# Attention and two feed-forward layers on one core: the first batch's operations each in a fine step of its own, with doubled raw, value and probability buffers

## The edit

1. The first stretch now has 1042 steps in place of 44, and a table for each kind of operation gives each pair's operation its own step. In this stretch an engine has at most one or two operations in a step, so the tables fix each engine's order freely. Pairs 0 to 4 and the beginning of pair 5 are in the tables.
2. While pairs 0 to 3 run, `q_raw`, `k_raw`, `vm_raw` and `vm` have two buffers, and `prob` has a second one that pairs 0 and 2 use. They lie in space that the feed-forward layer uses later. The waits for free buffers follow.
3. SP: pair 1's and pair 2's loads come at the start, the loads of the first six weight units after the second pair's `qn_raw`.
4. The first stretch ends later in the attention: pair 4 has done a seventh turn and its first part, pair 5 the scores of tiles 4 and 3. The four splits of x for chunk 0 are spread over the stretch.
5. In the woven stretch attention runs further ahead of the feed-forward units, and the order of kinds within a step changes: ACT does tanh, x_half, pt_hi, g_hi and then exps (before: exps ahead of g_hi); POOL does g_lo before the scaling of `prob`. Scores of tile 4 come one step earlier. Idle steps lie elsewhere.

The amounts of computation are the same. `load_qn` and its waits (for phi_sum and phi_z of the pair before) are unchanged; `qn_raw` and `z_row` stay single.

```diff
-FIRST = STEPS * ALONE + 8
+FIRST = 1042
+WOVEN_FROM = FIRST - 11
...
-SCORES = {0: 4, 1: 3, 3: 2, 5: 1}
+SCORES_AT = steps([[0, 10, 119, 145], [183, 247, 312, 340], [387, 414, 445, 509], [574, 592, 640, 701], [757, 827,
+                     879, 934], [1002, 1039, 1043, 1045]], [-1, 1, 3, 5])
...
+PHI_EXP_AT = steps([[], [230], [325], [504], [641], [829]], [-4])
...
-        prob, at = place("prob", [P, p_at(TAIL, 1), P], F32, at)
+        t, at = place("prob0", [P, p_at(TAIL, 1), P], F32, at)
+        prob = [t, place("prob1", [P, p_at(TAIL, 1), P], F32, x_at)[0]]
...
+        q_raw = [t, place("q_raw1", [P, TQ + P], F32, th_at)[0]]
+        k_raw = [t, place("k_raw1", [P, S], F32, th_at + 4 * (TQ + P))[0]]
+        vm_raw = [t, place("vm_raw1", [P, NV, D], F32, g_at)[0]]
+        vm = [t, place("vm1", [P, NV, 2, D], F32R, g_at + 4 * NG * CH)[0]]
...
+        def raw_free(p):
+            return max(p - 1, 0) if p < BATCH else BATCH - 1 if p == BATCH else p
...
             def load_qk(p):
-                if p:
-                    sp.wait_ge(k_split, p)
-                    sp.wait_ge(q_split, p)
+                if raw_free(p):
+                    sp.wait_ge(k_split, raw_free(p))
+                    sp.wait_ge(q_split, raw_free(p))
...
             load_qn(0)
-            sp.wait_ge(vm_zeroed, 1)
+            load_qk(1)
             load_v(0)
-            load_qk(1)
-            for unit in range(NW):
-                load_w(unit)
+            load_v(1)
+            load_qk(2)
             for s in range(LASTSTEP):
+                if s == 145:
+                    for unit in range(NW):
+                        load_w(unit)
```

More of the change, by code:

```diff
@@ new lines, with steps @@
+LAST_UNIT = {(4, 0): 2, (3, 0): 3, (3, 1): 4, (2, 0): 5, (2, 1): 6, (1, 0): 8, (1, 1): 8, (0, 0): 9, (0, 1): 9}
+PARTS = [0, 1, 2, 3]
+PARTS_NEED = [7, 7, 9, 9]
+def steps(early, later):
+    at = {}
+    for p in range(NP):
+        for n, s in enumerate(early[p] if p < len(early) else [WOVEN_FROM + STEPS * (p - BATCH) + x for x in later]):
+            at.setdefault(s, []).append((p, n))
+    return at
+WOVEN_FROM = FIRST - 11
+SCORES_AT = steps([[0, 10, 119, 145], [183, 247, 312, 340], [387, 414, 445, 509], [574, 592, 640, 701], [757, 827,
+                     879, 934], [1002, 1039, 1043, 1045]], [-1, 1, 3, 5])
@@ L125, in exps_of @@
[L125 to L143, removed]
@@ L462, in w_loads, with stores @@
             return 16 * (unit // NW + 1)
+        def stores(unit):
+            return 16 * sum(x % NW == unit % NW and is_split(x) for x in range(unit + 1))
         def y_place(m, at, n):
@@ L650, in _ @@
                 w = woven(s - 1)
+                for i, e in NORMS_AT.get(s, ()):
+                    normalise(i, e)
+                for i, _ in PHI_Z_AT.get(s, ()):
+                    phi_times_z(i)
+                for i, _ in PHI_LAST_AT.get(s, ()):
+                    phi_last(i)
+                for i, part in V_LOW_AT.get(s, ()):
+                    v_low(i, part)
+                if first_pass(s, W_LOW_EARLY) is not None and MLP[first_pass(s, W_LOW_EARLY) % NM][0] == "H":
+                    w_low(first_pass(s, W_LOW_EARLY))
@@ L684, in _ @@
-                if pair_at(s, 4, 1):
-                    q_low(pair_at(s, 4, 1))
+                for i, _ in PHI_Z_AT.get(s, ()):
+                    phi_times_z(i)
+                for i, _ in PHI_LAST_AT.get(s, ()):
+                    phi_last(i)
+                for i, part in V_LOW_AT.get(s, ()):
+                    v_low(i, part)
+                if first_pass(s, W_LOW_EARLY) is not None and MLP[first_pass(s, W_LOW_EARLY) % NM][0] == "H":
+                    w_low(first_pass(s, W_LOW_EARLY))
@@ L980, in unit_lo @@
[L980 to L989 removed]
+                dve.wait_ge(exp_done, len(EXPS) * i + EXPS_AFTER[t])
@@ new lines, in sums, with unit_lo @@
+                dve.tensor_scalar(inv_sum[i % 2][:, c], row_sum[i % 2][:, c], 1e-9, None, ALU.add).then_inc(eps_done, 1)
+                dve.wait_ge(eps_done, tile_place(i, t) + 1)
+                dve.reciprocal(inv_sum[i % 2][:, c], inv_sum[i % 2][:, c]).then_inc(inv_done, 1)
+            def unit_lo(i, u):
+                unit = UNITS[u]
+                dve.wait_ge(pt_hi_done, unit_place_of(i, u) + 1)
+                dst, n = unit_place(pt_lo, unit)
+                hi, _ = unit_place(pt_hi, unit)
+                dve.tensor_tensor(dst, unit_source(bank[turn_bank(i, u)], unit, n), hi.bitcast(F32), ALU.subtract)\
+                    .then_inc(pt_lo_done, 1)
@@ L1319, in values @@
                     for pt in (pt_hi, pt_lo):
-                        mm = pe.matmul(out[:, (t - first) * D:n], vm[:, 2 * j + h].rearrange("p s d -> p (s d)"),
+                        mm = pe.matmul(bank[VALUE_BANKS[h]][:, (t - first) * D:(end - first) * D],
+                                       vm[v_buffer(p)][:, 2 * j + h].rearrange("p s d -> p (s d)"),
                                        pt[:, h, PT_STEP * j + t:PT_STEP * j + end], start=False,
@@ L1378, in mlp @@
                 slots = [h_index(c, 4 * g + k) % NG for k in range(4)]
-                back(unit, unit_bank(unit), [g_hi[:, x] for x in slots], [g_lo[:, x] for x in slots],
+                back(unit, unit_bank(unit)[:, 0:CH], [g_hi[:, x] for x in slots], [g_lo[:, x] for x in slots],
                      h_index(c, 4 * g + 3) + 1)
```

759 lines of the change are left out of this document (394 added, 365 removed), and 15 rows, old and new, of tables (EXPS_AT, HIGHS_AT, LOWS_AT, NORMS_AT).

## The program it belongs to

```python
scores = scale * q @ k.T                       # B, H, S, D = 4, 8, 576, 64; causal mask
a = exp(scores - max) ; a /= a.sum + 1e-9 ; local = a @ v
q_p = phi(q)                                   # phi(x) = where(x > 0, x, exp(x) - 1) + 1
mem_out = (q_p @ M_prev) / (q_p @ z_prev + 1e-6)
x = g * mem_out + (1 - g) * local              # g = sigmoid(beta), per head
x: [B*S, H*D] = [2304, 512]
h = x @ w_in ; x = (h * sigmoid(h)) @ w_out    # 512 -> 2048 -> 512
h = x @ w2_in ; solu = h * softmax(h)          # 512 -> 1024
out = (layernorm(solu) * g_ln) @ w2_out        # 1024 -> 512
```

## The kernel as it stood

| | before |
|---|---|
| median of 3 runs | 875.06 us (874.63 to 880.2) |
| the profiled execution | 880.67 us, of which span 878.8 us |
| granted TensorE clock, mean | 0.967 |
| busy: PE, DVE, ACT, POOL | 94%, 60%, 46%, 37% |
| chain that ended last: PE | 78% of the span |

### One profiled run, no edit

The page is one execution under the profiler, slowest core; times in us unless marked ns, Lnnn a source line. Parts: engine busy times, 40 slices in busy tenths (PEclk is TensorE's granted clock), DMA queues, the critical chain, the costliest instruction groups (busy, mean ns, idle before and its releaser), DMA issues.

```text
span 878.8 us, 13106 instructions
## 1 busy us (share of the span) xinstructions
PE 830.0 (94%) x4576; PEld 704.0 (80%) x4576; DVE 523.1 (60%) x1003; ACT 405.0 (46%) x897; POOL 328.0 (37%) x350
## 2 busy tenths in 40 slices
PE   3977799999899999999999999999999999999998
PEld 2655678877788888878888879999998888888886
DVE  4777665677675575675475543154426666666764
ACT  3676666666656555555655434334121222222222
POOL 3667647586545444544544324133120000000000
PEclk8788779999999999999999999999999999999999
DMA  6222237666675455455444337433300000000001
GB/s 174 60 81 63 57 122 237 217 217 194 226 253 171 141 186 169 142 167 170 153 151 158 122 130 307 138 121 120 130 15 4 22 24 24 24 24 24 24 13 37
DMA packets 67480, 105.63 MB, mean 120 GB/s; under 512 B 29024, under 2 KB 40288, under 8 KB 67168
## 3 DMA queue, kind: packets, MB, share of 16 engines
q1 hardware_dynamic: 67120, 104.85, 37.3%
q10 hardware_dynamic: 304, 0.05, 0.0%
HBM read 83.38 MB, written 21.50 MB: 119 GB/s over the span
## 4 chain that ended last, share of the span: by engine, by line
PE 78%; DVE 6%; DMA 4%; ACT 4%; POOL 3%; SPq 2%; issue 2%; ACTq 0%
PE banks L1355 20%; PE banks L1343 19%; PE banks L1413 11%; PE banks L1482 11%; PE banks L1292 5%; PE banks L1320 4%; PE banks L1249 2%; DMA wr_raw<-in_w_out 2%; PE banks L1471 2%; DVE pt_lo L984 1%; DVE neg_max L970 1%; PE banks L1254 1%; SPq L493 1%; DMA z_row<-in_z_prev 1%; ACT prob L715 1%
## 5 line engine op out<-in xcount | busy, mean ns | idle before, releaser
L1355 PE MATMUL banks<-g_hi,wr 128*128 128x512 f32 (+1 forms) x640 | 198.7, 378 | 3.3 <-POOL g_lo L641 2.1
L624 POOL TENSOR_SCALAR prob<-prob,inv_sum,gate_all 128x576 f32<-128x576 f32 (+2 forms) x144 | 96.3, 680 | 111.3 <-DVE inv_sum L978 111.3
L1355 PEld LDWEIGHTS banks<-g_hi,wr 128*128 128x128 f32 x640 | 119.2, 189 | 19.5 <-issue 4.8
L1343 PE MATMUL banks<-xc_hi,wr 128*128 128x512 f32 x384 | 130.2, 405 | 0.8 <-DVE x_t L1029 0.8
L1355 PE MATMUL banks<-g_lo,wr 128*128 128x512 f32 (+1 forms) x320 | 118.1, 369 | 0.0
L984 DVE TENSOR_TENSOR pt_lo<-banks,pt_hi 128x512 fp32r<-128x512 f32 x144 | 83.3, 586 | 45.6 <-ACT pt_hi L721 44.8
L715 ACT ACTIVATE prob<-banks,neg_max 128x576 f32<-128x576 f32 (+2 forms) x144 | 78.3, 548 | 33.3 <-DVE neg_max L970 28.9
L641 POOL TENSOR_TENSOR g_lo<-gu,g_hi 128x512 fp32r<-128x512 f32 x48 | 61.9, 1290 | 82.9 <-ACT g_hi L761 82.9
L721 ACT ACTIVATE pt_hi<-banks 128x512 fp32r<-128x512 f32 x144 | 74.6, 520 | 36.3 <-PE banks L1292 33.7
L697 POOL TENSOR_TENSOR st<-st 128x1 f32<-128x1 f32 x18 | 9.9, 551 | 210.2 <-DVE st L1166 210.2
L1343 PEld LDWEIGHTS banks<-xc_hi,wr 128*128 128x128 f32 x384 | 73.5, 191 | 16.0 <-DVE x_t L1029 1.3
(11 more groups left out here) (126 smaller groups left out, 1784.7 us busy)
## 6 DMA issues: line engine op xcount, KB each, us to landing
wr<-split_w SPq DMA_DIRECT2D x96, 512.0 KB, 3.4
split_w<-wr SPq DMA_DIRECT2D x32, 512.0 KB, 4.6
k_raw<-in_k_t SPq DMA_DIRECT2D x16, 288.0 KB, 3.1
out<-o SPq DMA_DIRECT2D x18, 256.0 KB, 2.0
q_raw<-in_q_t SPq DMA_DIRECT2D x16, 256.0 KB, 2.7
vm_raw<-in_v_main SPq DMA_DIRECT2D x16, 256.0 KB, 2.6
wr_raw<-in_w_in SPq DMA_DIRECT2D x16, 256.0 KB, 3.8
wr_raw<-in_w_out SPq DMA_DIRECT2D x16, 256.0 KB, 4.0
```

The source lines that it names most:

```text
L624: pool.tensor_scalar(pr, pr, inv_sum[p % 2][:, columns(t, h)], gate, ALU.mult, ALU.mult).then_inc(prob_done, 1)
L1343: mm = pe.matmul(out_bank, w[:, a, k], x[:, k], start=(i == 0), stop=(i == 3 * KC - 1))
L1355: mm = pe.matmul(out_bank, w[:, a, k], g, start=(i == 0), stop=(i == 11))
```

## Timing with the edit

Faster: a run takes 1.2% less time than it did.

The changed kernel takes 865.05 us (median of 4 runs, 864.45 to 869.11), the kernel before, beside it, 876.06 us (874.63 to 880.2). The ratio is 0.9877, with a 95% interval of 0.983 to 0.9923: 11.0 us faster, where the sum said 8.0. The profiled execution took 864.45 us, 16.2 less than that of before (880.67).

A forecast was written before the change was run, and what follows sets the result against it. PE bounds from 114 us on; before that nobody is full, DVE nearest. -3.84 + 1.45 - 8.0 + 3.0 - 0.6 = -8.0 us takes the median 875.06 to 867.0 us; range 857 to 876.

The forecast's parts named there:

- Bound from the clock: Chunk 0: PE busy 140.16 of 145.06 us, so at most 4.9 us could be won there.
- Woven stretch, -0.6: Woven stretch: g_hi and g_lo earlier halve waits for g_lo, -1.0; exps behind g_hi cost +0.4; together -0.6 us.
- The slower rival: Woven stretch: exps behind g_hi reach PE's scores late, 16.8 us lost, 884 us in all; chance 0.12.
- Moved work, -3.84: Pair 4 and 5 work moved ahead of the first feed-forward matmul takes 3.84 us of PE from the PE-bound stretch.
- The 1.45 us of DVE work: First stretch: the moved work gives DVE a row maximum of 0.76 us and a pt_lo of 0.7, +1.45 us.
- Finer order, -8.0: First stretch: DVE's waits shrink by 5.0 us for x_half and 3.0 for pt_hi, -8.0 us.
- Doubled buffers, 0: First stretch: early loads cover almost nothing shown as waited for; second prob counted in the 8.0; memsets cost 0.
- Wait for z_row, +3.0: First stretch, near 40 us: ACT reaches pair 2's phi early and stands for single-buffered z_row, +3.0 us unabsorbed.
- DVE and POOL, 0: Changed meetings of DVE and POOL operations that block each other in SBUF: left at nothing in the sum.
- The rival: First stretch: DVE and POOL block each other, 7 two-input DVE operations lose 7.7 us, 875 us; chance 0.10.
- First stretch: The first stretch would end 3.6 us earlier, near 110.4 us, with more done in it.
- The signs of being wrong: Stretch ending no earlier than 114 us, k_lo and phi rows over 1.5 us common, or PE's exp waits over 7 us.

The follow-up runs named there:

- after_again: The changed kernel itself, run again unchanged on the same chip as three other runs: 865.93 us, ratio 0.9872 to the kernel before.
- before_new_kinds: The kernel before with only the changed kernel's order of kinds within a step of the woven stretch: 881.05 us, ratio 1.0064 to the kernel before.
- stretch_as_before: The changed kernel with each engine's first-stretch order put back, moved work at its end, doubled buffers and woven order kept: 873.6 us, ratio 0.9982 to before.
- phi2_late: The changed kernel with pair 2's phi work put behind the next two turn copies and two exps: 864.55 us.
- no_eps: The changed kernel without DVE's addition of 1e-9 to the row sums ahead of their reciprocals: 862.87 us, ratio 0.9845 to the kernel before.

## Review

### Why the prediction came out, point by point

The time lies in the range, on the side of the forecast, and the change is faster by 1.2%. But the sum met it by two errors of opposite sign: the first stretch gave less than its terms (3.6 us expected, 0.7 to 2.4 measured), the woven stretch much more (4.4 expected, 9.5 to 11.1 measured). That 8.0 is so near to 11.0 is in part luck.

- **Bound from the clock.** The step "the most that anything there could win is 4.9 us" took PE's busy time in chunk 0 for work. 3.0 us of it were the half clock of its first 6 us, visible in the earlier trace rows: the first matmul of a unit lasts 0.78 us at 113.98 and 0.48 at 123.32. It hid nearly half of what the woven stretch gave beyond the sum.
- **Woven stretch, -0.6.** Mis-sized: about -7.3 (11.1 less 3.84), of which 3.7 are idle and 3.5 clock; -5.6 against after_again, with 1.9 of clock. The half clock at the start of chunk 0, 2 to 3 us of this, goes in every kernel with the moved work and is not the woven order's. Waits for `g_lo` and for exps went to nothing (I had 1 and under 4). The slower rival, exps late behind `g_hi`, has its counterpart in before_new_kinds: 5 us slower, by POOL's scaling and not by ACT's exps. With the new table those waits are not there.
- **Moved work, -3.84.** The 33 matmuls left the woven stretch as counted. But they were not nearly free ahead of it: with the old order they and their turns lengthen the first stretch by about 6 us. The 1.45 us of DVE work was too small a price in that order; what they cost in the new one no run shows.
- **Finer order, -8.0.** Right in size: 8.1 us between stretch_as_before and the medians of after. `x_half` fell from 6.5 to 0.6 (1.5 expected). `pt_hi` fell from 15.0 to 0.8, and I had kept 12: the wait moved to the other side of the ring, where PE waits for `pt_lo`.
- **Doubled buffers, 0.** Right for `prob`, wrong for the raw buffers, 7 us. The step read from rows of the old order that loads were early enough, and so left out that the new order asks for q of pair 2 at 21.9 us. The 8.0 above needs them.
- **Wait for z_row, +3.0.** Place and length were right (40.46 us, 3.25 us), its price was not: 0.5 to 1.4 us by the medians, not clear of noise. DVE was the late one there, as its busy time and PE's waits for `pt_lo` suggest.
- **DVE and POOL, 0.** The rival had the size: DVE's busy time in the stretch rose from 74.5 to 82.5 us, 1.45 of it moved work. It had the wrong instructions: `k_lo` kept its mean (5.7 us before, 5.9 after, for five), while short TENSOR_SCALARs were held: the additions ahead of the reciprocals took 3.3 us in the stretch before and 7.9 in the changed kernel, 4.6 of the rise. By the medians it cost 2 to 3 us of time, not 7.7, within intervals that overlap. The Trainium skill (SBUF — State Buffer, "Who interferes with whom") names `tensor_scalar` among the operations that can enter a mode in which GpSimd is shut out or shuts out; the trace agrees for 128 x 2 and 128 x 4 (held) and shows 128 x 1 free.
- **First stretch.** 110.4 expected, 111.58 measured. Against the 113.98 of one execution that is a gain of 2.4, against the middle of three (112.3) it is 0.7.
- **The signs of being wrong.** None came: one `k_lo` of five lasted over 1.5 us, as before, and PE had no wait for exps between 115 and 520 us. The first sign, an end of the stretch no earlier than 114 us, said little, since the kernel before itself ends it at 109.93 to 113.98.

### What to carry to other kernels

A finer order, the buffers that let it run ahead and the table it hands over to are worth most together: parts of this change tried without the rest made the kernel 5 to 8 us slower than before, all of them together make it 11 us faster. In a stretch that counts as bound by PE, read the clock row before taking busy time for work, and remember that slow microseconds may follow a small wait. When an engine's waits vanish but its busy time grows, look for short instructions whose durations spread.

### What the runs showed of the hardware

**A short wait can cost more than itself.** phi2_late and the changed kernel have the same wait of 1.7 us near 496 us. In the 6 us behind it PE did 25 matmuls at a granted clock of 0.72 in the one and 32 at 1.00 in the other; their woven stretches are 400.67 and 399.07 us.

```profile
495.08:501.08 6.00, 6.00 (x25) 4.90 (x26) 0.84 (x2) 4.17 (x10) 0.22 (x1) 0.72 0.01 3
```

```profile
496.79:502.79 6.00, 6.00 (x32) 5.08 (x33) 1.54 (x3) 4.18 (x10) 0.21 (x1) 1.00 0.11 30
```

So the same wait pays 1.6 us of clock in one execution and nothing in the next. Of the eight profiles with it, four have the longer woven stretch (400.7) and four the shorter (399.1). Time and mean clock go together from one execution of a kernel to the next: of 17 of the kernel before on one chip the fastest took 872.11 us at a mean clock of 0.988, the slowest 880.64 at 0.965.

**DVE is held by POOL on short instructions.** A TENSOR_SCALAR on 128 x 2 or 128 x 4 float32 in SBUF that began inside a TENSOR_TENSOR of POOL ended with it, after 0.3 to 1.2 us in place of 0.15 (seven of 20 in the first stretch of the changed kernel). The one on 128 x 10 was held too, for up to 1.61 us in no_eps. RECIPROCAL at the same places took 0.14 to 0.17, and neither row maxima nor `pt_lo` (one input in PSUM) grew. What lets 128 x 1 go free was not tried.
